# Attention with a gated mixture of experts: which engine sums the exponentials, and where ScalarE copies the first outputs

### What is the reference?

```python
# q, k, v: (4, 8, 576, 64)
def _attn_ref(q, k, v):
    scores = scale * np.matmul(q, k.transpose(0, 1, 3, 2))
    mask = block_i >= block_j                    # blocks of 64 positions
    scores = np.where(mask, scores, -1000000000.0)
    scores = scores - np.max(scores, axis=-1, keepdims=True)
    attn = np.exp(scores)
    attn = attn / (np.sum(attn, axis=-1, keepdims=True) + 1e-09)
    return np.matmul(attn, v)

# x: (2304, 512), w1: (4, 512, 1024), w2: (4, 1024, 512)
def _moe_ref(x, domain_probs, w1, w2):
    p = domain_probs / (domain_probs.sum(-1, keepdims=True) + 1e-09)
    for e in range(E):
        h = np.maximum(x @ w1[e], 0.0)
        out += p[:, e:e + 1] * (h @ w2[e])
```

### What was edited?

The addition of the 1e-9 goes from VectorE's reduction to one GpSimd addition. GpSimd issues it first in each turn of the loop, then `scale_tail`, then `widen_inverse` (before: `widen_inverse`, then `scale_tail`). VectorE's reciprocal comes one instruction later, behind the remainder of chunk 2's first transposes. ScalarE copies the first head's output of chunks 0 and 1 ahead of the roundings of chunk 4's transposes instead of behind them, for all pairs but the last.

```diff
--- before.py
+++ after.py
@@ -543,6 +543,13 @@
                                                    v_split[r][:, h, :, own].bitcast(F32), ALU.subtract)
                 last.then_inc(v_ready, 1)
 
+            def add_eps(p):
+                pool.wait_ge(exp_done, EXPS * (p + 1))
+
+                wait(pool, inv_ready, p)
+                nc.gpsimd.tensor_tensor(sum_eps[:, :, :], prob_sum[:, :, :, 0], prob_sum[:, :, :, 1],
+                                        ALU.add).then_inc(eps_added, 1)
+
             def scale_tail(p):
                 pool.wait_ge(inv_ready, p + 1)
                 nc.gpsimd.tensor_scalar(probs[FULL][:, 0, 0:FULL * P], probs[FULL][:, 0, 0:FULL * P], inv_sum[:, FULL, 0:1], 1.0,
@@ -584,10 +591,11 @@
             for t in range(PAIRS + 1):
                 if t == 2:
                     own_gates()
+                if t > 0:
+                    add_eps(t - 1)
+                    scale_tail(t - 1)
                 if 0 < t < PAIRS:
                     widen_inverse(t - 1)
-                if t > 0:
-                    scale_tail(t - 1)
                 if 2 < t < EARLY + 3:
                     x_lo_of(t - 3)
                 if t == PAIRS:
@@ -708,9 +716,11 @@
                 if now:
                     exp(t, 1, (1,))
                 if before and now:
+
+                    move_output(0, t - 1, 0)
                     transposed_hi(t - 1, 4, 0)
                     transposed_hi(t - 1, 4, 1)
-                if before:
+                elif before:
                     move_output(0, t - 1, 0)
                 if now:
                     exp(t, 2)
@@ -772,10 +782,6 @@
                     nc.vector.reduce_max(neg_max[:, c, 0:1], scores_of(p, c, 0), AX.XY,
                                          negate=True).then_inc(max_ready, 1)
 
-            def add_eps(p):
-                dve.wait_ge(exp_done, EXPS * (p + 1))
-                nc.vector.reduce_sum(sum_eps[:, :, :], prob_sum[:, :, :, :], AX.X).then_inc(eps_added, 1)
-
             def inverse(p):
                 dve.wait_ge(eps_added, p + 1)
 
@@ -999,9 +1005,8 @@
                 if before:
                     add_output(1, t - 1, 0)
                 if now:
-                    add_eps(t)
+                    transposed_lo(t, 2, 0)
                     inverse(t)
-                    transposed_lo(t, 2, 0)
             hidden(0, 1)
             h_sums(0, 1)
             add_output(2, PAIRS - 1, 1)
```

### What did one profiled run look like?

How to read it: one execution, slowest core, us unless ns; L and a number is a source line. 1 busy time by engine, 2 the same in 40 slices (tenths; PEclk the granted TensorE clock), 3 DMA queues, 4 the chain that set the end, 5 groups by cost and what they waited for, 6 DMA issues and landing times.

```text
span 964.2 us, 16444 instructions
## 1 busy us (share of the span) xinstructions
PE 954.8 (99%) x6306; PEld 852.1 (88%) x6306; DVE 760.4 (79%) x1294; ACT 504.1 (52%) x937; POOL 155.9 (16%) x215
## 2 busy tenths in 40 slices
PE   9999999999999999999999999999999999999998
PEld 7888888888989899998999999899998999999997
DVE  6999999999999998767767867776786766677765
ACT  7999888855455544434434444443443334344543
POOL 7799777710000000000000000000000000000000
PEclk9999999999999999999999999999999999999999
DMA  3343334047566567876656677665667766565752
GB/s 107 82 128 91 89 89 151 17 137 257 178 200 225 184 198 253 251 224 206 217 181 199 212 254 223 208 214 177 201 211 234 227 204 213 179 205 187 241 191 91
DMA packets 71582, 176.79 MB, mean 183 GB/s; under 512 B 27088, under 2 KB 28624, under 8 KB 71504
## 3 DMA queue, kind: packets, MB, share of 16 engines
q1 hardware_dynamic: 71504, 175.73, 57.6%
HBM read 154.18 MB, written 21.53 MB: 182 GB/s over the span
## 4 chain that ended last, share of the span: by engine, by line
PE 96%; ACT 1%; DVE 1%; issue 1%
PE banks L1140 41%; PE banks L1284 33%; PE banks L1100 6%; PE banks L1121 5%; PE banks L1245 5%; PE banks L1079 4%; PE banks L1081 1%; ACT probs L617 1%; PE banks L1132 1%; DVE x_raw L801 1%; ACT x_moved L628 1%; PE banks L1160 0%; DVE pT_lo L794 0%; PE banks L1085 0%; DVE neg_max L769 0%
## 5 line engine op out<-in xcount | busy, mean ns | idle before, releaser
L670 ACT CAST h_hi<-h_sum 128x512 fp32r<-128x512 f32 (+2 forms) x224 | 146.0, 652 | 362.5 <-DVE h_sum L875 230.5
L1284 PE MATMUL banks<-w_hi,h_hi 128*128 128x256 f32 x896 | 253.5, 283 | 0.0
L1284 PE MATMUL banks<-w_lo,h_hi 128*128 128x256 f32 x896 | 253.5, 283 | 0.0
L1284 PE MATMUL banks<-w_hi,h_lo 128*128 128x256 f32 x896 | 253.0, 282 | 0.0
L1140 PE MATMUL banks<-x_lo,w_hi 128*128 128x512 f32 (+1 forms) x640 | 237.6, 371 | 0.1
L1140 PE MATMUL banks<-x_hi,w_lo 128*128 128x512 f32 (+1 forms) x640 | 236.9, 370 | 0.0
L1140 PE MATMUL banks<-x_hi,w_hi 128*128 128x512 f32 (+1 forms) x640 | 235.5, 368 | 0.0
L875 DVE SCALAR_TENSOR_TENSOR h_sum<-banks,gate 128x512 f32<-128x512 f32 (+1 forms) x160 | 101.9, 637 | 128.3 <-PE banks L1140 128.1
L1284 PEld LDWEIGHTS banks<-w_hi,h_lo 128*128 128x128 f32 x896 | 171.5, 191 | 5.2 <-DVE w_lo L851 0.2
L1284 PEld LDWEIGHTS banks<-w_lo,h_hi 128*128 128x128 f32 x896 | 171.5, 191 | 4.9
L1284 PEld LDWEIGHTS banks<-w_hi,h_hi 128*128 128x128 f32 x896 | 171.5, 191 | 0.0
(11 more groups left out here) (104 smaller groups left out, 1227.9 us busy)
## 6 DMA issues: line engine op xcount, KB each, us to landing
w_raw<-w SPq DMA_DIRECT2D x131, 512.0 KB, 3.7
w_hi<-sums_d SPq DMA_DIRECT2D x48, 512.0 KB, 5.7
w_lo<-sums_d SPq DMA_DIRECT2D x48, 512.0 KB, 6.7
w_late<-w SPq DMA_DIRECT2D x29, 512.0 KB, 4.4
qk_raw<-qk SPq DMA_DIRECT2D x15, 608.0 KB, 3.8
sums_d<-w_hi SPq DMA_DIRECT2D x16, 512.0 KB, 5.6
sums_d<-w_lo SPq DMA_DIRECT2D x16, 512.0 KB, 6.9
v_raw<-v SPq DMA_DIRECT2D x32, 160.0 KB, 3.0
```

The costliest lines, as they stand in the source:

```text
L670: nc.scalar.copy(h_hi[r][:, first:end, 0:half], h_sum[r][:, first:end, 0:half]).then_inc(h_hi_done, 1)
L1284: last = nc.tensor.matmul(banks[:, P_BANK[p], words], x[r][:, a, tokens], y[r][:, w, :], start=i == 0 and t == 0 and m == 0, stop=i == STA ...
```

### How fast was the old version?

| | |
|---|---|
| time, median of 3 (lowest to highest) | 965.92 us (965.76 to 966.35) |
| profiled execution: time, span | 966.02 us, 964.2 us |
| busy PE / DVE / ACT / POOL | 954.8 / 760.4 / 504.1 / 155.9 us |
| the chain that ended last | PE 96%, ACT 1%, DVE 1%, issue 1% |
| one steady pair in the attention part | 11.66 us (attend starts at 150.27 and 161.93) |
| busy from 154 to 166 us: PE / DVE / ACT / POOL | 11.78 / 11.16 / 10.75 / 9.48 of 12 us |
| granted TensorE clock | full in every slice |

### What was expected?

TensorE was taken to set the end, in a ring with ScalarE and VectorE where delays count up to 15 times. Terms of about -0.02 us a pair, times 15, gave -0.3 us: 965.6 us, range 962.8 to 969.0.

### Faster or slower?

The edit hardly moved the run time (+0.24%).

The changed kernel took 968.34 us (median; lowest 967.62), the kernel before 966.16 us beside it: a ratio of 1.0024, with a 95% interval of 1.0016 to 1.0032. The change made the kernel slower by about 2.2 us. The profiled execution took 968.11 us, its span is 966.2 us (before: 964.2).

The account below looks back on a forecast made before the run.

Parts of the forecast that it names:

- Moving the reduction off VectorE gains nothing, since VectorE idles there: On VectorE in each pair: taking away the 0.17 us reduction where VectorE idles anyway gains nothing.
- The reciprocal costs 0.16 us there and 0.06 us behind: Reciprocal directly ahead of the next pair's first row maximum: about 0.16 us there, some 0.06 us reaching the following transpose.
- The earlier tail gains 0.13 us a pair: Tail scaled before the inverse is widened: step to the last chunk's transposes falls from 0.24 to 0.11 us, 0.13 gained.
- The copy and the two roundings fill ScalarE until 161.30 instead of 161.32: First output copy, then two roundings, fill ScalarE until the next exponentials at about 161.30, against 161.32 before.
- The new pair's second transposes come 0.2 us later, and TensorE gets it back from two stalls: Remainders behind the roundings delay these transposes about 0.2 us; TensorE loses stalls of 0.16 and 0.13 us in return.
- The other stall: TensorE's stall of 0.13 us two steps after the one at 160.05, claimed to vanish.
- The prediction's sum: Per pair: 0.06 - 0.13 + 0.2 - 0.13 - 0.02, about -0.02 us; times 15, -0.3 us.
- the stall of 0.16 us: TensorE's stall at 160.05, which the prediction said TensorE loses in return for the later second transposes.
- The late remainders hold TensorE, 969 us: Strongest slower path: late remainders hold TensorE 0.2 us each pair, stalls behind not shrinking, 969 us; slower given 0.24.

### Why was the prediction wrong?

**Main cause of the measured time.** GpSimd works through its instructions in order, and the addition was put behind the splits of the turn (the next pair's queries and keys, then this pair's V). In four turns GpSimd also has the remainder of an output (1.41 us) to make, and there its queue ends 1.8 us after the exponential sums are ready (63.86 against 62.03 us). VectorE stood 1.10 us before the reciprocal in such a turn, 4.3 us in all, and the next pair's row maximum behind it; each of the four turns took 12.60 us instead of 11.66, +3.8 us. With the addition alone back on VectorE the turns were 11.50 us and the kernel took 963.57 us, 0.9980 (0.9971 to 0.9990) of the kernel before; with the addition left on GpSimd but issued ahead of V's subtractions in those turns they were 11.50 us as well, and the kernel took 964.54 us. The whole change took 968.34 us, 1.0024 (1.0016 to 1.0032) of the kernel before. The forecast was a gain of 0.3 us, to 965.6 us; it was a loss of 2.2 us.

**"Moving the reduction off VectorE gains nothing, since VectorE idles there": right, but only half of the step.** With the addition back on VectorE, and with it on GpSimd early enough, the four turns were the same 11.50 us. But the prediction asked what VectorE gets back and never asked when GpSimd could do the addition. That missing term, put at nothing without a reason, is the step that failed: it measured +0.94 us in each of four turns. The timeline before would have shown it. In a turn with an output's remainder the sums were ready at 61.72 us (61.53 + 0.19), while V's subtractions ran from 61.59 to 63.28 us:

```profile
61.53 0.19 ACT L617 ACTIVATION_READ_ACCUMULATOR probs<-banks,neg_max 128x1 f32 x1
61.59 1.69 POOL L542 TENSOR_TENSOR v_split<-v_raw,v_split 128x320 fp32r<-128x320 f32 x2
61.75 0.17 DVE L777 TENSOR_REDUCE sum_eps<-prob_sum 128x10 f32<-128x20 f32 x1 [0.38 <-ACT probs L617]
```

The steady turn that the prediction was read from has no such remainder. In the changed kernel GpSimd stands free for 0.98 us before the addition in a turn of this kind:

```profile
157.41 0.20 POOL L550 TENSOR_TENSOR sum_eps<-prob_sum 128x10 f32<-128x10 f32 x1 [0.98 <-ACT probs L625]
```

The forecast assumed one kind of turn, fifteen times. In the Trainium skill, the page "Perfetto Trace Analysis", section "Tensor Engine Instruction (MATMUL, LD_WEIGHTS)", says that VectorE, ScalarE and GpSimd are strictly first in, first out; the trace agrees, as the addition starts at 63.86 us, right behind the subtractions, though its data lay ready at 62.03.

**The new order on GpSimd, which scales the last chunk (the tail) first: in the four turns the head start is nearly lost.** The output's remainder starts 3.29 us after the first row maximum of its turn (54.91 - 51.62), before 3.35 us (54.29 - 50.94). Before, GpSimd idled 0.8 us ahead of the widening of the inverses and 0.2 us ahead of the output's remainder; now it idles 1.49 us ahead of the remainder, which waits for ScalarE's rounding:

```profile
54.91 1.41 POOL L569 TENSOR_TENSOR x_lo<-x_raw,x_hi 128x576 fp32r<-128x576 f32 x1 [1.49 <-ACT x_hi L641]
```

From the start of the remainder (54.91 us) to the start of the addition (63.86) is 8.95 us, and the way from the addition back to the next remainder (67.51) is 3.65 us: the ring of 12.60 us. In the Trainium skill, the page "GPSIMD Engine Reference", section "Elementwise — side-by-side cycle accounting", puts an operation with two inputs at about 2.6 cycles an element, held by a read port that both inputs share. The trace agrees that the second input costs time, and no run here shows the port: on 576 elements the two-input subtraction took 1.41 us and the one-input rounding 0.68 us.

**"The reciprocal costs 0.16 us there and 0.06 us behind": smaller.** From its start to the row maximum's is 0.12 to 0.13 us, and the turns are 11.5 us with the reciprocal late or in its old place.

**"The earlier tail gains 0.13 us a pair": the step was sized right, its worth was not.** From the matmul ahead of the last chunk's transposes to their start, 0.24 us became 0.11 to 0.12. But with GpSimd's new order alone the turn stayed at 11.66 us (kernel 966.27 us), since ScalarE still waited for the transposes that VectorE releases.

**"The copy and the two roundings fill ScalarE until 161.30 instead of 161.32": wrong in size.** The prediction counted the roundings with 0.48 and 0.37 us; issued back to back they take 0.64 us from the first start to the next instruction, 0.21 us less. The matmuls that the copy waits for come another 0.17 us earlier by the earlier tail. With both orders chunk 2's exponential starts 3.33 us after its scores, before 3.71: 0.38 us earlier. Together the two orders shortened the turn by 0.16 us (11.66 to 11.50), where the forecast had 0.02 for the whole change, and made a kernel of 963.87 us, 0.9971 (0.9955 to 0.9987) of the time before. Neither did anything alone (966.19 us with ScalarE's, 966.27 us with GpSimd's). In the changed kernel the eight steady turns behind the four gave back 1.39 us of the 3.8.

**"The new pair's second transposes come 0.2 us later, and TensorE gets it back from two stalls": partly.** They came 0.11 to 0.13 us later. The stall before the last chunk's second transposes did not go: it was 0.16 us before and is 0.31 us on the weight load in the changed kernel.

```profile
162.39 0.14 PEld L1105 LDWEIGHTS banks<-ident,probs 128*128 128x128 f32 x1 [0.31 <-issue]
```

It merely stopped holding ScalarE. The other stall, ahead of chunk 1's transposes, did go, and it gave more than the 0.13 us booked. It isn't an "issue" time as the text on the kernel before has it: the row of the kernel before names ScalarE's exponential, and the exponentials now come earlier.

```profile
152.83 0.20 PEld L1100 LDWEIGHTS banks<-ident,probs 128*128 128x128 f32 x2 [0.34 <-ACT probs L617]
```

From the new pair's second transposes to the next turn's scores of chunk 2 took 7.50 us before and takes 7.22 to 7.23 us now, a gain of 0.27 us. The prediction's sum also leaves out the stall of 0.16 us that its text gives back; with it the sum would have been -0.18 us a pair, -2.7 us in all, and further from the measured time.

**"The late remainders hold TensorE, 969 us": the end came near it for another reason.** The measured 968.34 us lies just under the range's upper end of 969.0 us, which this path had set; that fit is luck. Late remainders were real where ScalarE's order stood alone: they cost 0.27 us a turn, and the earlier exponentials gave it back (966.19 us). In the changed kernel the turns in which they act without the late addition got shorter.

### What carries over to other kernels?

A small instruction handed to an idle-looking engine is done when that engine's queue gets to it, so compare the time at which its input is ready with the end of the work queued ahead, in every kind of turn and above all in the fullest one, not in a typical one. If several engines release one another in a ring, two reorderings can each be worth nothing and together shorten the turn; a change tried alone and found useless may be half of a gain. When instructions are issued back to back, read the step from start to start in a trace that has them so; the sum of the durations can be too long.

### What did the runs show of the hardware?

An addition of 128x10 elements takes GpSimd 0.20 us, little more than VectorE's reduction of the same sums (0.17 us), and VectorE's reciprocal starts 0.04 us after it ends (63.86 + 0.20 to 64.10): the engine and the hand-over were cheap, the queue was not. ScalarE's roundings of 128x384 and 128x256 take 0.48 and 0.37 us when each waits for its input, and 0.64 us from the first start to the next instruction's when they follow one another. The copy of 0.37 us ahead of them did not overlap with them: 0.39 us from its start to the first rounding's (169.37 to 169.76).
